# Transposes of r moved to another PSUM bank and ahead of those of kb; masked scores times v moved behind the input transposes

### What does this kernel compute?

```python
# batch 4, heads 8, seq 768, head_dim 40
for t in range(S):
    y[:, :, t] = np.einsum('bhd,bhde->bhe', rt, state)
    Sa = np.einsum('bhde,bhe->bhd', state, at)
    state_decay = state * wt[:, :, None, :] - np.einsum('bhd,bhe->bhde', Sa, bt)
    state = state_decay + np.einsum('bhd,bhe->bhde', vt, kt)
x = y as (batch, seq, 320); x = _moe_ref(x, ...); out = _moe2_ref(x, ...)
```

### What does the change do?

TensorE transposes r into the second bank of p1 instead of p0, ahead of the transposes of kb instead of behind the last product of y, and waits there for n_done and s_out. ACT copies r ahead of kb_n instead of behind vp_t and the issue of the loads of v. The product of masked scores and v no longer waits for r_out and stands behind the transposes of w, k, b and a; the transposes of the state and the products of line 922, which write p1, wait for r_out instead.

```diff
@@ -561,6 +561,15 @@
                         rows = slice(be * HP + C, be * HP + 2 * C)
                         act.activation(vp[rows, c % RV, :, :, 0:D], p0[rows, :, 0:8 * D].rearrange("p i (h d) -> p i h d", d=D),
                                        ACT.Copy).then_inc(p_out, 1)
+                ur = unit(s - R_LAG)
+                if ur is not None:
+                    act.wait_ge(r_full, ur + 1)
+                    if ur >= 2 * RR:
+                        act.wait_ge(y_full, last_use(ur - 2 * RR) + 1)
+                    for x in range(2):
+                        rows = slice(x * HP, (x + 1) * HP)
+                        act.activation(r_t[rows, (ur // 2) % RR, ur % 2, :, x].rearrange("p n b c t -> p n (b c t)"),
+                                       p1[rows, 1].rearrange("p (n t) -> p n t", t=P), ACT.Copy).then_inc(r_out, 1)
                 if u is not None:
                     act.wait_ge(kbn_full, u + 1)
                     if u >= RK:
@@ -579,15 +588,6 @@
                                    ACT.Copy).then_inc(vt_out, 1)
                     if c + RV < NC:
                         load_v(c + RV)
-                ur = unit(s - R_LAG)
-                if ur is not None:
-                    act.wait_ge(r_full, ur + 1)
-                    if ur >= 2 * RR:
-                        act.wait_ge(y_full, last_use(ur - 2 * RR) + 1)
-                    for x in range(2):
-                        rows = slice(x * HP, (x + 1) * HP)
-                        act.activation(r_t[rows, (ur // 2) % RR, ur % 2, :, x].rearrange("p n b c t -> p n (b c t)"),
-                                       p0[rows, 1].rearrange("p (n t) -> p n t", t=P), ACT.Copy).then_inc(r_out, 1)
                 cy = chunk(s - LAG - 1)
                 if cy is not None and cy % 2 == 1:
                     act.wait_ge(y_done, cy + 1)
@@ -758,21 +758,6 @@
                 u, c, cy, un = unit(s), chunk(s - LAG), chunk(s - LAG - 1), unit(s + 1)
                 if c == 0:
                     pe.wait_ge(blank, 4)
-                if c is not None:
-                    par = c % 2
-                    pe.wait_ge(scanned, 2 * min(s + 1, NU))
-                    if c:
-                        pe.wait_ge(z_added, c)
-                    pe.wait_ge(r_out, 2 * min(max(s - R_LAG, 0), NU))
-                    pe.wait_ge(v_in[c % RV], 64 * (c // RV + 1))
-                    pe.wait_ge(n_done, 2 * units_of(c)[1] + 2)
-                    for n in range(PAIRS):
-                        uh, at = units_of(c)[n // 2], 2 * par + n % 2
-                        for be, bi in SIDES:
-                            rows = slice(be * HP, be * HP + C)
-                            pe.matmul(p0[bi * HP:(bi + 1) * HP, be, n * 2 * D:(n + 1) * 2 * D],
-                                      n_t[rows, uh % RN, bi, at].rearrange("p x t -> p (x t)"), vp[rows, c % RV, bi, 2 * n:2 * n + 2, 0:D],
-                                      start=n == 0, stop=False, skip_group_check=True)
                 n = wsg_tile(s)
                 if n is not None:
                     pe.wait_ge(gm.raw_in[1], 16)
@@ -808,6 +793,20 @@
                     wait_raw(pe, "a", a_in, u)
                     transposes(p2[:, 0], four(raw["a"][pair % 2], u % 2)).then_inc(a_full, 1)
                 if c is not None:
+                    par = c % 2
+                    pe.wait_ge(scanned, 2 * min(s + 1, NU))
+                    if c:
+                        pe.wait_ge(z_added, c)
+                    pe.wait_ge(v_in[c % RV], 64 * (c // RV + 1))
+                    pe.wait_ge(n_done, 2 * units_of(c)[1] + 2)
+                    for n in range(PAIRS):
+                        uh, at = units_of(c)[n // 2], 2 * par + n % 2
+                        for be, bi in SIDES:
+                            rows = slice(be * HP, be * HP + C)
+                            pe.matmul(p0[bi * HP:(bi + 1) * HP, be, n * 2 * D:(n + 1) * 2 * D],
+                                      n_t[rows, uh % RN, bi, at].rearrange("p x t -> p (x t)"), vp[rows, c % RV, bi, 2 * n:2 * n + 2, 0:D],
+                                      start=n == 0, stop=False, skip_group_check=True)
+                if c is not None:
                     if c:
                         pe.wait_ge(z_done, c)
                     for h in range(H):
@@ -821,6 +820,7 @@
 
                     if u is not None or unit(s - 1) is not None:
                         pe.wait_ge(n_done, 2 * min(s, NU))
+                    pe.wait_ge(r_out, 2 * min(s - R_LAG, NU))
                     if c >= 2:
                         pe.wait_ge(ar_done, c - 1)
                     for be in range(2):
@@ -861,6 +861,14 @@
                 if s == NC + LAG:
                     pe.wait_ge(gm.small_in, 32)
                     pe.transpose(cols_bank, gm.rows_raw[:], ident[0:FT + 3 * 2 * FT, 0:FT + 3 * 2 * FT]).then_inc(gm.cols_full, 1)
+                ur = unit(s - R_LAG)
+                if ur is not None:
+                    pe.wait_ge(r_in, 32 * (ur + 1))
+                    if u is not None:
+                        pe.wait_ge(n_done, 2 * u)
+                    if c is not None:
+                        pe.wait_ge(s_out, c + 1)
+                    transposes(p1[:, 1], [raw_r[:, 2 * h:2 * h + 2].rearrange("p x d -> p (x d)") for h in range(4)]).then_inc(r_full, 1)
                 if u is not None:
                     pe.wait_ge(k_scaled, u + 1)
                     pe.wait_ge(b_scaled, u + 1)
@@ -897,16 +905,6 @@
                             last = pe.matmul(p2[bi * HP:bi * HP + D, be, h * C:(h + 1) * C], kb_n[rows, uh % RK, cp, h % 4, bi, :],
                                              ar_sb[rows, bi, h, :], start=False, stop=True, skip_group_check=True)
                     last.then_inc(y_full, 1)
-                ur = unit(s - R_LAG)
-                if ur is not None:
-                    pe.wait_ge(r_in, 32 * (ur + 1))
-                    if u is not None:
-                        pe.wait_ge(a_scaled, u + 1)
-                    if c is not None:
-                        pe.wait_ge(z_added, c + 1)
-                    elif ur:
-                        pe.wait_ge(r_out, 2 * ur)
-                    transposes(p0[:, 1], [raw_r[:, 2 * h:2 * h + 2].rearrange("p x d -> p (x d)") for h in range(4)]).then_inc(r_full, 1)
                 if u is not None:
                     if cy is not None:
                         pe.wait_ge(ar_done, cy + 1)
@@ -915,6 +913,7 @@
                     if u:
                         pe.wait_ge(n_done, 2 * u)
                     pe.wait_ge(a_scaled, u + 1)
+                    pe.wait_ge(r_out, 2 * min(max(s - R_LAG + 1, 0), NU))
                     for c2 in range(2):
                         for j in range(4):
                             for bi in range(2):
```

### Where does the old version spend its time?

The page is one execution under the profiler, slowest core; times in us unless marked ns, Lnnn a source line. Parts: engine busy times, 40 slices in busy tenths (PEclk is TensorE's granted clock), DMA queues, the critical chain, the costliest instruction groups (busy, mean ns, idle before and its releaser), DMA issues.

```text
span 878.8 us, 27146 instructions
## 1 busy us (share of the span) xinstructions
PE 797.5 (91%) x11941; PEld 737.9 (84%) x11941; DVE 536.6 (61%) x802; ACT 398.1 (45%) x545; POOL 296.8 (34%) x548
## 2 busy tenths in 40 slices
PE   4787989888989989787889999999999999999998
PEld 4676878777878878676768999999999999999998
DVE  6886667666666774423445748644496346952476
ACT  2223335335334434433447438642486317771275
POOL 5288881850860888850002020030201220020200
PEclk9977889889899987778899999999999999999999
DMA  9997776685784654263325000100101001010001
GB/s 115 140 138 124 90 112 116 86 132 87 93 104 96 101 129 105 49 164 52 68 51 174 1 14 23 65 0 1 37 1 63 1 1 37 19 46 1 1 1 46
DMA packets 239056, 58.92 MB, mean 67 GB/s; under 512 B 229312, under 2 KB 234332, under 8 KB 238940
## 3 DMA queue, kind: packets, MB, share of 16 engines
q1 hardware_dynamic: 167292, 44.73, 26.8%
q10 hardware_dynamic: 71648, 12.46, 10.2%
HBM read 43.01 MB, written 14.16 MB: 65 GB/s over the span
## 4 chain that ended last, share of the span: by engine, by line
PE 77%; issue 6%; DMA 4%; DVE 4%; POOL 3%; SPq 3%; ACT 2%; ACTq 0%; DVEq 0%; POOLq 0%
PE p L1111 41%; PE p L751 14%; PE p L922 4%; PE p L849 3%; PE p L1203 3%; PE p L773 3%; PE p L818 3%; PE p L859 2%; PE p L836 2%; PE p L878 2%; PE p L897 2%; DMA raw_r<-in_r_dram 2%; POOL t_half L490 2%; POOL prod L487 1%; DVE n_t L731 1%
## 5 line engine op out<-in xcount | busy, mean ns | idle before, releaser
L1426 POOL TENSOR_TENSOR big<-stage,big 128x1024 fp32r<-128x1024 f32 x12 | 28.8, 2397 | 272.9 <-DVE stage L1366 272.9
L1111 PE MATMUL p<-xs,w 128*128 128x384 f32 x560 | 110.1, 335 | 0.0
L1111 PE MATMUL p<-wsg_hi,big 128*128 128x384 f32 x384 | 98.5, 335 | 2.0 <-ACT stage L1265 1.7
L1111 PEld LDWEIGHTS p<-xs,w 128*128 128x128 f32 x560 | 98.5, 188 | 0.3
L487 POOL TENSOR_TENSOR t_half<-t_pair 128x30 f32<-128x30 f32 (+14 forms) x120 | 67.5, 562 | 86.5 <-DMA t_pair<-m_more 48.2
L1111 PE MATMUL p<-wo,big 128*128 128x320 f32 x576 | 87.3, 309 | 0.0
L1111 PEld LDWEIGHTS p<-wo,big 128*128 128x128 f32 x576 | 85.3, 188 | 1.2 <-issue 1.2
L1111 PEld LDWEIGHTS p<-wsg_hi,big 128*128 128x128 f32 x384 | 69.6, 188 | 3.0 <-ACT stage L1265 2.3
L490 POOL TENSOR_TENSOR t_pair<-t_pair,t_half 128x30 f32<-128x30 f32 (+14 forms) x120 | 68.6, 571 | 9.4
L524 ACT ACTIVATE x_sb<-p 32x320 f32<-32x320 f32 x48 | 20.6, 428 | 106.8 <-PE p L818 106.2
L1275 ACT ACTIVATE big<-tmp 128x768 fp32r<-128x768 f32 x16 | 13.6, 848 | 95.5 <-DVE tmp L1386 95.5
(11 more groups left out here) (158 smaller groups left out, 1782.2 us busy)
## 6 DMA issues: line engine op xcount, KB each, us to landing
vp<-in_v_dram ACTq DMA_DIRECT2D x96, 40.0 KB, 3.0
raw_r<-in_r_dram SPq DMA_DIRECT2D x48, 80.0 KB
x_scratch<-y_t ACTq DMA_DIRECT2D x48, 80.0 KB
out_dram<-stage SPq DMA_DIRECT2D x11, 320.0 KB, 2.3
stage<-in_moe_w_sg_dram SPq DMA_DIRECT2D x1, 2304.0 KB, 9.9
tmp<-x_scratch SPq DMA_DIRECT2D x3, 768.0 KB, 4.5
raw_b<-in_b_dram SPq DMA_DIRECT2D x24, 80.0 KB, 5.3
stage<-in_b_dram SPq DMA_DIRECT2D x20, 80.0 KB
```

The source lines that it names most:

```text
L1111: last = pe.matmul(out_of(p, half), l, r, start=step == 0 and first, stop=step == steps - 1 and not part)
L1426: pool.tensor_tensor(dst, src, hi.bitcast(F32), ALU.subtract).then_inc(sem_, 1)
```

### How fast was the old version?

| | |
|---|---|
| median of 3 runs | 883.85 us |
| the profiled execution's own time | 880.82 us |
| its span in the profile | 878.8 us |
| mean granted TensorE clock | 0.929 of full speed |
| TensorE matmul (PE) busy | 797.5 us (91%) |
| TensorE weight load (PEld) busy | 737.9 us (84%) |
| VectorE (DVE) busy | 536.6 us (61%) |
| ScalarE (ACT) busy | 398.1 us (45%) |
| GpSimd (POOL) busy | 296.8 us (34%) |

### What happened to the run time?

The kernel now needs 1.1% less time.

The changed kernel takes 872.69 us (median of 4 runs, 870.79 to 876.48), and the kernel before, timed beside it, 883.18 us. The ratio is 0.989 with a 95% interval of 0.9845 to 0.9936: about 10 us faster. The profiled execution took 871.28 us, and its mean granted TensorE clock was 0.965 (0.929 before).

The account below looks back on a forecast made before the run. TensorE was taken to bound the stretch, waiting for ACT's copy of r. From 883.85 us, -15 (last steps) - 18 (ordinary steps) + 22 (exposed load of r) = -11 us gave 873 us, 8 times in 10 between 857 and 887.

Parts of the forecast that it names:

- ACT's issue of the loads of v ahead of the copy of r made the gap: Before each score product (line 773) TensorE waits for ACT's copy of r behind those issues; idle time sums to 31.3 us.
- the eight last steps give 15 us: Eight last steps, without w, k, b or a left: 2 of roughly 3 us idle per step come back, 15 us.
- the load of r would be exposed by about 22 us: Six steps loading a set of n_t: 3.5 to 4 us of work now stands behind r's flight, about 22 us back.
- the loads of r cannot come sooner: In SP's step: r's loads hang on n_t of the step before, and that on the product of line 922.
- the ordinary steps gain 18 us from the gap and the clock: Some ten ordinary steps: 18 us gained, from the remaining 16 us of idle time and the clock that falls after gaps.
- DVE's and ACT's other work should not bind: Other work of DVE and ACT: claimed not to limit the changed kernel; no term in the sum.
- The rival: Ordinary steps: r late too, stalls followed by lower clock, 5 us lost instead of 18 gained, about 896 us; slower: 0.18.

### Why the prediction came out at the measured time, and which of its steps did not hold

The main cause. The change ends one wait of TensorE and exposes another, and what is left as a gain comes from the clock. In the kernel before, TensorE's first product of a step (masked scores times v) waited 31 us in all for ACT's copy of r, which stood behind ACT's issue of the loads of v; the change removes that wait entirely. It also moves the transposes of r about 4 us forward in the step, while SP's load of r stays behind the stores of n_t, and TensorE now waits 26.8 us for it (2.5 us before). Over the whole kernel TensorE is idle for 18.2 us more (99.5 against 81.3 us), but the same 11,941 matmuls are busy for 27.8 us less (769.7 against 797.5 us), at a mean granted clock of 0.965 instead of 0.929. The difference is the 10 us.

In time, the two kernels are nearly level while units are prepared: the update of the state z starts 5.8 us later in the changed kernel for chunk 0 and 4.0 us later for chunk 16 (354.7 against 350.7 us). Behind it SP has no stores ahead of the load of r, and the seven steps to chunk 23 take 86.2 instead of 101.7 us: 8.9 us less busy time and 6.6 us less idle time. About 2 us are lost behind the last update.

Other runs show both sides of this. With the loads of r issued at the top of SP's step the changed kernel took 858.91 us, 13.8 us less, and the wait for r fell to 5.0 us; the same early load in the kernel before gave only about 3 us (ratio 0.9963). And with nothing but ACT's order turned round in the kernel before, the copy of r first and then the issue of the loads of v, it took 863.55 us. The new place of the product adds nothing to the change: with it put back at the head of the step and r left as changed, the kernel took 872.37 us against 872.69. Moved alone, with r as before, it gained as well, 866.19 us.

Point by point:

- That ACT's issue of the loads of v ahead of the copy of r made the gap: right. With only this order turned round in the kernel before, the wait of the product fell from 31.0 to 12.2 us. The Trainium skill has the rule (PSUM — Partial Sum Buffer, section Engine vs sequencer instructions) that ScalarE's queue is strictly first in, first out; the trace agrees, as four issues held the copy for 3.06 us late in the stretch.
- That the eight last steps give 15 us, 2 of roughly 3 us of idle time each: right in size only (101.7 to 86.2 us over seven steps), and partly by luck. The seven waits of the kernel before in this stretch were of 1.5 to 3.2 us and 15.5 us in all, 2.2 us on the mean. All of them went, but other waits came in, 6.9 us ahead of three products of x_sb among them, so idle time fell by 6.6 us; the other 8.9 us came from the clock (0.80 to 0.90). The reason for less than the whole wait does show: in one of the steps with stores of y, ACT issues four of them until 412.5 us, its copy of x starts only at 412.55, and TensorE waits 1.32 us for it.
- That the load of r would be exposed by about 22 us, in the six steps in which SP also loads back a set of n_t: right. The wait grew by 24.3 us, in 7 waits of 2.2 to 5.1 us. Six of them are in those six steps, 24.6 us together; of the ordinary steps one waited, for 2.23 us, and in the others r was in time. The reason given, that the loads of r cannot come sooner because they hang on n_t, holds for SP's order as it stands and not for the load itself: moved to the top of SP's step it came sooner, and 13.8 us were gained.
- That the ordinary steps gain 18 us from the gap and the clock: right in the sum (18 gained and 22 lost were to leave the changed kernel 4 us behind, and it is 4.0 us behind at chunk 16), but not in what makes it up. The prediction took it from the remaining 16 us of idle time and from the clock. In fact, between the updates of chunks 0 and 16 TensorE's busy time fell by 21.4 us for the same matmuls, as the granted clock rose from 0.89 to 0.97 of full speed, and its idle time rose by 19.6 us. With runs of the changed kernel that spread over 5.7 us, an agreement to a tenth is luck.
- The step that failed is "DVE's and ACT's other work should not bind". The product of x_sb, which reads what DVE and ACT copy out of PSUM, waits 26.3 us, where it waited 5.4; 4.0 us of that is for the load of t_sb. DVE goes from n_t through e_t, kb_t and a_t to its half of x_sb in one row; with the gap at the head of the step gone, TensorE reaches the product ahead of it. In one step DVE ends its copy at 277.67 us (276.66 and 1.01) and the product starts at 277.78 after 0.81 us of idle time. The wait comes with the end of that gap and not with the new place of r: in the kernel before with ACT's order alone turned round it is 18.7 us. The clock, which the prediction had in its sum only in passing, made up for this term. The two errors had opposite signs, and the figure of 873 us owes part of its closeness to that.
- The rival, r late in every step and each stall followed by the lower clock, 896 us: it did not happen. In an ordinary step, at 301.09 us, the transposes of r began with no wait, and not every stall was followed by slow matmuls: those of 5.14, 4.85, 4.28 and 3.79 us for r were, those of 2.23, 2.85 and 3.68 us were not.

TensorE's clock, in the trace: behind the wait of 4.28 us for r, eight transposes of kb take 1.91 us, and in the ordinary step after it 1.04 us: the lower and the higher of the two levels, 1.2 and 2.4 GHz. Before the change, with gaps of 1 to 3 us at the boundaries and a clock of 0.89 over the stretch, the mean lay further towards 1.2 GHz. The length of a gap alone does not decide it. Two gaps of the same length, first in the kernel before (the four transposes behind it take 1.11 us), then in the changed one (0.66 us):

```profile
260.12 1.34 PE L773 MATMUL p<-vp,n_t 32*64 32x80 f32 x32 [2.85 <-issue]
261.39 1.11 PE L751 MATMUL p<-stage 128*128 128x128 f32 x4
```

```profile
219.56 0.66 PE L751 MATMUL p<-stage,raw_r 128*128 128x128 f32 x4 [2.85 <-DMA raw_r<-in_r_dram]
```

The Trainium skill describes a swing between the two levels where TensorE idles often between groups of matmuls (TensorE: Matmul & The Clock Gate, section A second HAM failure mode: psum-queue depth-cycling). The trace agrees in part: the same matmuls cost 21.4 us less once the gap at the head of each step was gone, but the shorter and no less frequent gaps ahead of the product of x_sb, 0.8 to 1.7 us in most steps, left the clock at 0.97. No run changed the clock alone, so that the gap at the head of the step and not some other is what lowered it is argued and not shown.

What stays open, besides the clock: why the early load of r took 11.7 us and not 21.8 us out of TensorE's idle time. The waits for x_sb stayed equal (26.6 us), so it is not they. The wait ahead of the products from which DVE makes n_t rose from 0.3 to 4.9 us, and no run shows what it waits for.

### What carries over to other kernels?

A copy that frees a bank for the next step belongs ahead of any DMA issues on the same engine; four issues held it for 3 us late in the kernel here, and turning the order round gave as much as the larger rebuild. Before a consumer is moved forward in a step, look where its load is issued: if the load stands behind waits of the same step, move it with the consumer, since it cost 26.8 us of waits here, and four moved lines took 21.8 us of them and 13.8 us of the time back. A wait that is removed need not leave the idle time: 18.8 us less ahead of one product were 4.1 us less in all, as the next product waited instead. Two changes that each gain 1 to 2% by themselves need not add up, when one exposes a wait in the stretch where the other would gain.

### What did the runs show of the hardware that had not been expected?

The time went down by 10 us although TensorE was idle for 18.2 us more: the same 11,941 matmuls took 769.7 us instead of 797.5, at a mean granted clock of 0.965 instead of 0.929. With ACT's order alone turned round in the kernel before, 22.9 of the 27.0 us between the two profiled spans were busy time in the same way, and 4.1 us idle time. So this wait at the head of the step was dear less for its length than for the slower matmuls that went with it; what it is in the pattern of gaps that lowers the clock these runs do not show, since a gap of 2.85 us was followed by the lower level in one kernel and by the higher in the other.
